# A third attention tile turned by TensorE at the start of a three-part kernel, five normalisations moved to VectorE, and early turns of the identity

**Profiler page.** The page is one execution under the profiler, slowest core; times in us unless marked ns, Lnnn a source line. Parts: engine busy times, 40 slices in busy tenths (PEclk is TensorE's granted clock), DMA queues, the critical chain, the costliest instruction groups (busy, mean ns, idle before and its releaser), DMA issues.

```text
span 1310.1 us, 17871 instructions
## 1 busy us (share of the span) xinstructions
PE 1282.6 (98%) x5826; PEld 1071.5 (82%) x5826; DVE 1221.4 (93%) x1168; ACT 1141.8 (87%) x1314; POOL 431.0 (33%) x201
## 2 busy tenths in 40 slices
PE   7897999999999999999999999999999999999998
PEld 6785888888888888888888888888888888888876
DVE  5797999999999999999999999999999999999898
ACT  3776989989989899899899998998989989988997
POOL 1654325135143152350441522504415225132000
PEclk9998999999999999999999999999999999999999
DMA  9111220311202202202112022021120220210000
GB/s 337 19 33 32 58 57 9 65 47 19 64 18 46 56 8 64 52 12 64 24 40 56 8 64 56 8 64 30 34 57 9 62 55 2 57 37 21 9 9 17
DMA packets 118500, 58.23 MB, mean 44 GB/s; under 512 B 103104, under 2 KB 104256, under 8 KB 118208
## 3 DMA queue, kind: packets, MB, share of 16 engines
q1 hardware_dynamic: 117408, 57.64, 19.0%
q10 hardware_dynamic: 1056, 0.13, 0.1%
HBM read 16.84 MB, written 6.29 MB: 18 GB/s over the span
## 4 chain that ended last, share of the span: by engine, by line
PE 90%; DVE 6%; ACT 1%; POOL 1%; issue 1%; SPq 1%; DMA 1%; ACTq 0%
PE ps L898 37%; PE ps L874 37%; PE ps L779 7%; PE ps L766 7%; DVE g_lo L664 2%; DVE gate L658 2%; SPq L283 1%; PE ps L811 1%; PE ps L819 1%; POOL probs L343 1%; DVE negmax L570 1%; PE ps L827 0%; DMA kv_sb<-in_kv 0%; ACT gate L474 0%; DVE gate L653 0%
## 5 line engine op out<-in xcount | busy, mean ns | idle before, releaser
L664 DVE TENSOR_TENSOR g_lo<-gate,g_hi 128x1024 fp32r<-128x1024 f32 x384 | 549.5, 1431 | 7.7 <-ACT g_hi L488 7.7
L658 DVE SCALAR_TENSOR_TENSOR gate<-gate,ps 128x1024 f32<-128x1024 f32 x384 | 463.5, 1207 | 12.5 <-ACT gate L482 10.6
L488 ACT ACTIVATE g_hi<-gate 128x1024 fp32r<-128x1024 f32 x384 | 402.7, 1049 | 1.4 <-DVE gate L658 1.2
L348 POOL TENSOR_TENSOR pt_lo<-pt,pt_hi 128x1024 fp32r<-128x1024 f32 x66 | 158.8, 2407 | 623.1 <-ACT pt_hi L430 623.1
L898 PE MATMUL ps<-g_hi,w_hi 128*128 128x512 f32 x768 | 301.4, 392 | 2.7 <-DVE g_lo L664 1.3
L898 PE MATMUL ps<-g_hi,w_lo 128*128 128x512 f32 x768 | 299.5, 390 | 0.0
L898 PE MATMUL ps<-g_lo,w_hi 128*128 128x512 f32 x768 | 299.4, 390 | 0.0
L343 POOL TENSOR_TENSOR probs<-probs,rinv 128x768 f32<-128x768 f32 x96 | 223.9, 2342 | 70.4 <-DVE rinv L579 70.4
L474 ACT ACTIVATE gate<-ps 128x1024 f32<-128x1024 f32 x192 | 196.9, 1025 | 55.2 <-PE ps L874 55.1
L472 ACT ACTIVATE gate<-ps 128x1024 f32<-128x1024 f32 x192 | 196.1, 1021 | 50.5 <-PE ps L874 49.3
L482 ACT ACTIVATE gate<-gate 128x1024 f32<-128x1024 f32 x187 | 198.6, 1062 | 5.9
(11 more groups left out here) (75 smaller groups left out, 1403.2 us busy)
## 6 DMA issues: line engine op xcount, KB each, us to landing
pt<-turned_p SPq DMA_DIRECT2D x352, 96.0 KB, 2.2
out<-out_sb SPq DMA_DIRECT2D x94, 64.0 KB, 1.8
kv_sb<-in_kv SPq DMA_DIRECT2D x11, 512.0 KB, 7.9
q_in<-in_q SPq DMA_DIRECT2D x88, 64.0 KB, 2.2
w_raw<-in_moe_w_in SPq DMA_DIRECT2D x2, 1024.0 KB, 14.3
kv_sb<-in_kv SPq DMA_DIRECT2D x2, 256.0 KB, 11.9
out_sb<-in_q SPq DMA_DIRECT2D x1, 256.0 KB, 12.4
q_in<-in_q SPq DMA_DIRECT2D x1, 256.0 KB, 11.7
```

What stands on the lines that cost most here:

```text
L348: nc.gpsimd.tensor_tensor(piece(pt_lo, g), piece(pt, g), piece(pt_hi, g).bitcast(F32), ALU.subtract).then_inc(pt_lo_done, 1)
L488: nc.scalar.activation(g_hi[:, n % RING, :], gate[:, n % RING, :], ACT.Copy).then_inc(g_hi_done, 1)
L658: nc.vector.scalar_tensor_tensor(out=gate[:, n % RING, :], in0=gate[:, n % RING, :], scalar=6.0 if mlp == 1 else 1.0, in1=hidden, op0=ALU. ...
L664: nc.vector.tensor_tensor(g_lo[:, n % RING, :], gate[:, n % RING, :], g_hi[:, n % RING, :].bitcast(F32), ALU.subtract).then_inc(g_lo_done, 1)
```

**Starting point.**

| | before |
|---|---|
| median of 3 runs | 1312.5 us (1310.31 to 1312.52) |
| the profiled execution: its own time | 1311.85 us |
| its span in the profile | 1310.1 us |
| TensorE (PE) busy | 1282.6 us, 98% |
| VectorE (DVE) busy | 1221.4 us, 93% |
| ScalarE (ACT) busy | 1141.8 us, 87% |
| GpSimd (POOL) busy | 431.0 us, 33% |
| TensorE in the chain that ended last | 90% of the span |
| mean granted TensorE clock | 0.997 |

**Reference program.**

```python
def _attn_ref(q, kv, w_sr):            # q 1x12288x128, kv 1x384x32x128
    r = 4
    kv_pool = kv.reshape(B, H // r, r, W // r, r, C).mean(axis=(2, 4))
    kv_flat = kv_pool.reshape(B, -1, C) @ w_sr        # 768 keys
    k = v = kv_flat
    s = (1.0 / np.sqrt(C)) * (q @ k.transpose(0, 2, 1))
    a = np.exp(s - s.max(-1, keepdims=True))
    a /= a.sum(-1, keepdims=True) + 1e-09
    return a @ v

def _moe_ref(x, w_in, w_out):          # w_in 128x2048, w_out 2048x128
    h = x @ w_in
    return (h * np.clip(h + 3.0, 0.0, 6.0) / 6.0) @ w_out

def _moe2_ref(x, w_in, w_out):         # g: h above 1, 0 below -1, (h + 1)^2 / 4 between
    h = x @ w_in
    return g(h) @ w_out

out = _moe2_ref(_moe_ref(_attn_ref(q, kv, w_sr), moe weights), moe2 weights)
```

**Patch.** Tile 2 is turned by TensorE at steps 8 to 11, split out of PSUM by ScalarE and VectorE, and multiplied with the values at steps 14 and 15 into bank 7; its block turns on VectorE, its DMAs and its split on GpSimd are gone. The scores of tile 3 come at steps 12, 13, 14 and 16 instead of 9 to 12. Five of the first eight normalisations, (0, 2) and (1, 0) to (1, 3), are done by VectorE instead of GpSimd. TensorE turns the identity 24 times before the first part is pooled, 5 instead of 6 times after the parts of the first rows, and 3 times after those of the last rows but the final ones. The first scores wait for the high part of the keys, and only their second term for the low part. Some instructions on each engine change places.

```diff
--- before.py
+++ after.py
@@ -38,6 +38,8 @@
 
     LEAD = 2
 
+    FIRST = 3
+
     ALONE = PAIRS + 7
     blocks = [(t, p) for t in range(TILES) for p in range(PAIRS)]
     slots = [(1, *b) for b in blocks[:ALONE]]
@@ -66,7 +68,7 @@
         return {(1, 0): BANK_Y[2], (2, TILES - 1): BANK_Y[1]}.get((mlp, t), BANK_Y[mlp])
 
     def x_bank(a):
-        return 6 if a < LEAD else BANK_X
+        return (6, 6, 7)[a] if a < FIRST else BANK_X
 
     def score_bank(a, r):
         return {0: (6, 0, 2, 4), 1: (0, 2, 4, 6)}[a][r] if a < LEAD else BANK_X
@@ -82,30 +84,33 @@
 
     PIECES = 3
     scored = [(a, r) for a in range(4, TILES) for r in range(SUB)]
+    turned = [(a, r) for a in range(4, TILES) for r in range(SUB)]
+    pieces = [(a, g) for a in range(FIRST, TILES) for g in range(PIECES)]
     scores_at = {slot(a - LEAD, 0) + (1, 3, 5, 7)[r]: (a, r) for a, r in scored}
-    turn_at = {slot(a - LEAD, 4) + (1, 5, 6, 8)[r]: (a, r) for a, r in scored}
-    pieces = [(a, g) for a in range(3, TILES) for g in range(PIECES)]
+    turn_at = {slot(a - LEAD, 4) + (1, 5, 6, 8)[r]: (a, r) for a, r in turned}
     piece_at = {slot(a - 1, 0) + (7, 9, 11)[g]: (a, g) for a, g in pieces}
     values_at = {slot(a - 1, 0) + (9, 11, 13)[g]: (a, g) for a, g in pieces}
     x_at = {slot(a - 1, 0) + 14: a for a in range(3, TILES)}
     turn_q_at = {slot(a - LEAD - 1, 0) + 6: a for a in range(5, TILES)}
     high_q_at = {slot(a - LEAD - 1, 0) + 14: a for a in range(5, TILES)}
 
-    scores_at |= {n: (2, r) for r, n in enumerate((4, 5, 7, 8))}
-    scores_at |= {n: (3, r) for r, n in enumerate((9, 10, 11, 12))}
+    scores_at |= {n: (2, r) for r, n in enumerate((4, 5, 6, 7))}
+    scores_at |= {n: (3, r) for r, n in enumerate((12, 13, 14, 16))}
     exp_at = {n + 1: ar for n, ar in scores_at.items()}
-    turn_at |= {n: (2, r) for r, n in enumerate((6, 7, 9, 10))}
-    turn_at |= {n: (3, r) for r, n in enumerate((13, 15, 17, 18))}
+    turn_at |= {n: (3, r) for r, n in enumerate((14, 15, 16, 18))}
     BATCHED = 4
     invert_at = {n: ar for n, ar in exp_at.items() if ar[0] < BATCHED}
     invert_at |= {slot(a - LEAD, 0) + 8: (a, SUB - 1) for a in range(BATCHED, TILES)}
-    piece_at |= {n: (2, g) for g, n in enumerate((12, 13, 15))}
-    values_at |= {n: (2, g) for g, n in enumerate((14, 15, 16))}
     x_at |= {6: 1, 16: 2}
-    turn_q_at |= {4: 3, 15: 4}
-    high_q_at |= {8: 3, 17: 4}
-    first_values_at = {4: 1}
+    turn_q_at |= {4: 3, 10: 4}
+    high_q_at |= {7: 3, 17: 4}
+
+    first_values_at = {4: (1, (0, 1)), 14: (2, (0,)), 15: (2, (1,))}
+    first_turn_at = {n: (2, r) for r, n in enumerate((8, 9, 10, 11))}
+    first_high_at = {n: (2, r) for r, n in enumerate((8, 9, 10, 11))}
+    first_low_at = {n: (2, r) for r, n in enumerate((8, 9, 10, 11))}
     score_step = {ar: n for n, ar in scores_at.items()}
+    first_turn_step = {ar: n for n, ar in first_turn_at.items()}
     value_step = {ag: n for n, ag in values_at.items()}
     W_PIECE = 1024
     W_EACH = F // W_PIECE
@@ -119,6 +124,12 @@
         return SLOTS - 1 > n >= SLOTS - ALONE and (n - SLOTS + ALONE) % 3 == 1
 
     BODY = 2 * TILE_SLOTS
+
+    VECTOR_NORM = [(0, 2), (1, 0), (1, 1), (1, 2), (1, 3)]
+
+    def pool_normed(a, r):
+        return SUB * a + r + 1 - sum(x <= (a, r) for x in VECTOR_NORM)
+
 
     EARLY = 4
     LOOP_AT = slot(4, 0)
@@ -195,7 +206,8 @@
         first_q_in = [sem(f"first_q_in{a}") for a in range(LEAD)]
         q_loaded, qt_done, qt_hi_done, qt_lo_done = sem("q_loaded"), sem("qt_done"), sem("qt_hi_done"), sem("qt_lo_done")
         s_done, max_done, exp_done = sem("s_done"), sem("max_done"), sem("exp_done")
-        eps_done, rinv_done, norm_done = sem("eps_done"), sem("rinv_done"), sem("norm_done")
+        eps_done, rinv_done, norm_done, vector_normed = (
+            sem("eps_done"), sem("rinv_done"), sem("norm_done"), sem("vector_normed"))
         p_turned, p_moved = sem("p_turned"), sem("p_moved")
         first_turned, first_hi_done, first_lo_done, first_pv_done = (
             sem("first_turned"), sem("first_hi_done"), sem("first_lo_done"), sem("first_pv_done"))
@@ -246,7 +258,7 @@
             return tile[:].rearrange("p (r b i) -> p b r i", r=SUB, b=KB)[:, b, 2 * h:2 * h + 2]
 
         def first_bank(a, r):
-            return (BANK_X, 6)[r % 2] if a else score_bank(0, r)
+            return (score_bank(0, r), (BANK_X, 6)[r % 2], BANK_X)[a]
 
         def piece(tile, g):
             return tile[:].rearrange("p (g f) -> p g f", g=QUADS)[:, :, 2 * P * g:2 * P * (g + 1)]
@@ -277,7 +289,7 @@
 
 
             def move_probs(a, k=0):
-                sp.wait_ge(p_turned, SUB * (a - 1) + 2 * SUB * k)
+                sp.wait_ge(p_turned, SUB * (a - FIRST + 1) + 2 * SUB * k)
                 for b in range(QUADS):
                     for d in range(QUADS):
                         sp.dma_start(
@@ -308,7 +320,8 @@
             load_q(3)
             for t in range(3):
                 load_q(t + 4)
-                move_probs(t + 2)
+                if t + 2 >= FIRST:
+                    move_probs(t + 2)
             with sp.Fori(0, (TILES - 8) // 2) as k:
                 for t in (0, 1):
                     store(t, k)
@@ -344,7 +357,7 @@
                                         rinv[:, r:r + 1].to_broadcast([P, KEYS]), ALU.mult).then_inc(norm_done, 1)
 
             def probs_low(a, g, k):
-                pool.wait_ge(pt_hi_done, PIECES * (a - LEAD) + g + 1 + 2 * PIECES * k)
+                pool.wait_ge(pt_hi_done, PIECES * (a - FIRST) + g + 1 + 2 * PIECES * k)
                 nc.gpsimd.tensor_tensor(piece(pt_lo, g), piece(pt, g), piece(pt_hi, g).bitcast(F32),
                                         ALU.subtract).then_inc(pt_lo_done, 1)
 
@@ -358,20 +371,15 @@
                 nc.gpsimd.tensor_tensor(w_lo[:, cols], w_raw[:, cols], w_hi[:, cols].bitcast(F32),
                                         ALU.subtract).then_inc(w_split, 1)
 
-            weights_low(0)
             normalise(0, 0, 0)
             normalise(0, 1, 0)
-            normalise(0, 2, 0)
             normalise(0, 3, 0)
+            weights_low(0)
             weights_low(1)
-            normalise(1, 0, 0)
             weights_low(2)
-            normalise(1, 1, 0)
-            normalise(1, 2, 0)
-            normalise(1, 3, 0)
+            q_low(2, 0)
             weights_low(3)
             weights_low(4)
-            q_low(2, 0)
             weights_low(5)
             weights_low(6)
             normalise(2, 0, 0)
@@ -381,13 +389,10 @@
             normalise(2, 3, 0)
             normalise(3, 0, 0)
             normalise(3, 1, 0)
-            probs_low(2, 0, 0)
-            probs_low(2, 1, 0)
             normalise(3, 2, 0)
-            probs_low(2, 2, 0)
             q_low(4, 0)
+            normalise(3, 3, 0)
             weights_low(7)
-            normalise(3, 3, 0)
 
             def period(t, k):
                 for r in range(SUB):
@@ -416,32 +421,32 @@
 
             def softmax_exp(a, r, k):
                 act.wait_ge(max_done, SUB * a + r + 1 + 2 * SUB * k)
-                if 0 < a <= LEAD:
+                if 0 < a <= FIRST:
                     act.wait_ge(first_turned, SUB * (a - 1) + r + 1)
                 elif a:
-                    act.wait_ge(p_turned, SUB * (a - LEAD - 1) + r + 1 + 2 * SUB * k)
+                    act.wait_ge(p_turned, SUB * (a - FIRST - 1) + r + 1 + 2 * SUB * k)
                 bank = score_bank(a, r)
                 nc.scalar.activation(probs[:, r, :].rearrange("p (h k) -> p h k", h=2),
                                      ps[:, bank:bank + 2, 0:KHALF], ACT.Exp, bias=negmax[:, r:r + 1],
                                      accum_out=rowsum[:, r:r + 1]).then_inc(exp_done, 1)
 
             def probs_high(a, g, k):
-                act.wait_ge(p_moved, 16 * QUADS * QUADS * (a - 1) + 32 * QUADS * QUADS * k)
+                act.wait_ge(p_moved, 16 * QUADS * QUADS * (a - FIRST + 1) + 32 * QUADS * QUADS * k)
                 nc.scalar.activation(piece(pt_hi, g), piece(pt, g), ACT.Copy).then_inc(pt_hi_done, 1)
 
             def first_high(a, r):
                 act.wait_ge(first_turned, SUB * a + r + 1)
                 if a:
-                    act.wait_ge(first_pv_done, 2)
+                    act.wait_ge(first_pv_done, 2 * a)
                 bank = first_bank(a, r)
                 nc.scalar.activation(first_tokens(pt_hi, r), ps[:, bank:bank + 2, 0:KHALF],
                                      ACT.Copy).then_inc(first_hi_done, 1)
 
             def x_high(a, k):
-                if a < LEAD:
+                if a < FIRST:
                     act.wait_ge(first_pv_done, 2 * (a + 1))
                 else:
-                    act.wait_ge(pv_done, PIECES * (a - 1) + 2 * PIECES * k)
+                    act.wait_ge(pv_done, PIECES * (a - FIRST + 1) + 2 * PIECES * k)
                 nc.scalar.activation(x_hi[:, a % 2, :], ps[:, x_bank(a), :], ACT.Copy).then_inc(x_hi_done, 1)
 
             def weights_high(j):
```

(95 more changed lines are left out.)

**Effect.**

| | before | after |
|---|---|---|
| median | 1312.3 us | 1302.3 us |
| lowest to highest | 1310.31 to 1312.52 | 1302.07 to 1302.50 |
| the profiled execution: own time, span | 1311.85, 1310.1 us | 1302.07, 1300.3 us |
| TensorE busy | 1282.6 us | 1285.0 us |

A forecast was written before the change was run, and what follows sets the result against it. The prediction took TensorE to bound the kernel, counting only its waits and work in the first 120 us: 4.6 + 3 + 1.2 = 8.8 us gain, a little kept back for new waits, so 1304.0 us, range 1300.5 to 1309.0.

The forecast's parts named there:

- The tile: Tile 2's 5.2 us wait for moved probabilities and 1.9 us of half clock, less 2.5 us for four turns: net gain 4.6 us.
- The clock: Behind tile 2's wait the granted clock fell to 0.50; over about 4 us this cost some 1.9 us more.
- The normalisations: Waits for GpSimd's normalisations were 4.9 us over five turns; five of eight on VectorE should give about 3 us back.
- The start: VectorE's 2.46 us wait for the first keys should go; parts' arrival then sets the pace, so half counted, 1.2 us.
- The strongest way to the other side: Steps 8 to 11 each lose 3 us as ScalarE and VectorE wait for TensorE's turn: about 1316 us; slower given 0.04.

**Why the prediction of the time was right though all three of its terms were off.**

The main cause of the 10 us: tile 2's probabilities no longer take the way over VectorE's block turns, 16 DMAs and a split on ScalarE and GpSimd, for which TensorE stood idle. With that part of the change alone put back (and the steps of tile 3 with it) the kernel took 1310.1 us, so it is worth 7.8 of the 10.0 us. The early turns of the identity are worth 2.3 us by the medians (1304.6 us without them and the small moves beside them, with executions from 1302.7 to 1305.3), and the normalisations on VectorE with their reordering are worth nothing (1302.0 us without them). 7.8 + 2.3 - 0.3 = 9.8, so the parts add up, within what the medians allow.

**The total.** Predicted were 1304.0 us and a gain of 8.8 us before a small reserve; measured were 1302.3 us, inside the range of 1300.5 to 1309.0. The terms were 4.6 for the tile, 3 for the five normalisations moved to VectorE and 1.2 for the start; they measured 7.8, -0.3 and 2.3. The sum was near because the errors cancelled: 4.3 us too little in two terms against 3.3 too much in the third. That is luck, and not a check of the mechanism.

**The tile: right mechanism, mis-sized.** The prediction took the wait for the moved probabilities (5.2 us) and the half clock behind it (1.9 us), less four turns of 0.63 us. It called this wait the largest, which it was only once the steps ran: at the start TensorE had waited 7.5 us for the first column sums. What its term left out stood in the trace of before, further down the list of TensorE's waits:

```profile
PE ps L779 <- POOL pt_lo L348: 5.2, 1, 5.2
...
PE ps L874 <- DVE x_lo L590: 1.5, 1, 1.5
...
PE ps L874 <- DVE gate L658: 0.9, 1, 0.9
```

The 1.5 us is the same late tile once more: its product with the values ended just before its hidden matmuls were due, so TensorE had to wait for ScalarE and VectorE to split it. The 0.9 us is a gate soon after, at 131.03 us. With the short stops around them TensorE stood idle for 7.8 us between 64.7 and 147 us; in the same stretch after the change it was 0.2 us. 7.8 - 0.2 + 1.9 for the clock - 2.7 for added TensorE work (four turns, and 0.2 for the other form of the product) gives 6.8 of the 7.8 that the run measured; the rest is not itemised.

**The clock.** The 1.9 us that the prediction counted for the half clock was not a separate gain. With the gap filled by turns of the identity, and nothing else changed, the clock stayed full, but by the traces the lead grew by only 0.6 us, since TensorE then waited 0.56 us for a gate from VectorE and later for a low part from GpSimd; the time of that kernel, 1311.1 us, is not clearly apart from 1312.0. That the whole amount comes in where the wait goes too is how the sum above counts it; no run shows it by itself.

**The normalisations: wrong.** The step that failed is "with five of eight on VectorE, which has idle time there, I expect about 3 us back". The idle time was there, but three of the five ran beside a GpSimd instruction: one took 1.09 us instead of 0.60, and two in a row 3.26 us instead of 1.2. VectorE's next work behind those two was the first gate, for which TensorE then waited 1.9 us. With GpSimd held back the pair took 1.13 us and the wait was 0.3 us, so the collision is shown as the cause of both. The waits for GpSimd fell by about 3 us as forecast (4.2 to 1.4 us); 3.5 us came back as waits for VectorE, of 2.2 for gates and 1.3 for the low part of a turned tile. That the term would have come in without any collision is not shown: holding GpSimd back moved the collision to the last normalisation (2.26 us), and the kernel took 1303.7 us.

**The start: right mechanism, mis-sized.** I halved VectorE's wait of 2.46 us for the first keys because the arrival of the `kv` parts would set the pace. Behind that point it did, at two parts (waits of 0.22 and 0.24 us), but that cost next to nothing: the wait went whole, and the first scores began 2.3 us earlier. The gain varies between executions. Of the five profiles with the early turns four began the scores at 23.8 to 23.9 us; in the fifth, of the kernel with the third tile put back, the granted clock was 0.50 from 10 to 16 us, the turns took 0.22 us each instead of 0.12, and the scores began at 25.9 us. Of the three profiles without the early turns two began the scores at 26.1 us and one, of the kernel before with the gap filled, at 24.5 us. So the early turns do not fix when the fast pace begins; what makes the pace rise or fall in one execution is open.

**The strongest way to the other side** did not occur. It was that each of the steps 8 to 11 loses 3 us because the other engines must wait inside it for TensorE's turn. ScalarE does wait for the turn, 0.73 to 0.75 us in three of the four, but TensorE was busy without a stop in all of them:

```profile
70.00:80.00 10.00, 10.00 (x51) 8.37 (x50) 9.69 (x16) 9.25 (x15) 7.72 (x4) 1.00 0.02 3
80.00:90.00 10.00, 10.00 (x55) 8.41 (x54) 9.96 (x13) 7.79 (x10) 3.01 (x2) 1.00 0.04 7
90.00:100.00 10.00, 10.00 (x49) 8.57 (x48) 9.36 (x12) 8.32 (x12) 0.31 (x1) 1.00 0.14 21
```

**A rival that fell.** The tile's gain is not mainly GpSimd's lighter load: with as many columns of useless subtractions given back to GpSimd, at 84 to 92 us, the kernel took 1303.0 us, 0.7 us more.

**What to carry to other kernels.**

When an intermediate arrives late, add up every wait that hangs on it, not the longest one alone: here the 5.2 us wait had another of 1.5 us behind it. Look also at what makes it late: here 10.4 of the 12 us before the split went into issuing 16 DMAs one by one. Before work is moved to an engine with idle time, look at what runs beside it on the engine it may collide with, and at what stands next in its queue; a moved instruction that ends late turns one wait into another. And a wait and the slow clock behind it are one item: removing the clock's part alone gave 0.6 of 1.9 us.

**What the runs showed of the hardware.**

VectorE's normalisation (one tensor of 128x768 in SBUF times one scalar per partition, into SBUF) took 0.60 to 0.62 us alone, against 0.95 us for a subtraction of the same size with one input in PSUM. Beside a GpSimd subtraction one took 2.26 us in one kernel and 2.74 us in another; there it was the second of the pair that took 3.26 us together. That agrees with the Trainium skill, "VectorE: DVE Perf Modes", section "Mode 2×_2P", by which a one-input float32 instruction in SBUF reads and writes through both port pairs, and with "SBUF — State Buffer", section "Who interferes with whom": the second pair is GpSimd's, and whichever of the two starts first holds it for a whole instruction. The trace shows it both ways. The first of the pair began at 45.06 us, just ahead of GpSimd's piece (45.12), and took its 0.60 us, while that piece took 2.79 us instead of 2.40; the second of the pair stood behind the piece, which ended at 47.9 us, and ended 0.4 us after it. By the same section a VectorE instruction with two inputs in SBUF collides with a GpSimd one that reads SBUF; the trace agrees, with `g_lo` at 1.92 us instead of 1.21 beside the useless subtractions.

Turns of the identity are enough to keep TensorE's clock up: 46 of them over 5.2 us, with nothing else on the engine, left the granted clock at 1.00, where the same gap without them took it to 0.50. The Trainium skill, "TensorE: Matmul & The Clock Gate", section "PE-mode transpose", holds that the full clock does not engage for such transposes; these float32 turns did keep it, and the measurement decides. They also brought it: at the start of two of the profiles, where TensorE did nothing but the 24 turns, they took 4.5 us in all, with 5 of them at work in the first microsecond and 9 in the fourth. There the recorded clock reads 1.00 throughout, so this goes by the pace alone.
